# Last four steps of a dense layer taken token tile by token tile, and the last token chunk routed in two halves

### Which function is being tuned?

```python
x = attention(q, k, v, proj)          # 16 heads, head width 64; x is 1536 tokens x 512
h = x @ w_in                          # 512 -> 2048
g = np.where(h >= 1, h, np.where(h <= -1, 0.0, (h + 1) ** 2 / 4.0))
x = g @ w_out                         # 2048 -> 512, "second dense layer"
logits = x @ w_gate                   # 8 experts
noisy_logits = logits + np.log1p(np.exp(x @ w_noise)) * noise
top2 = np.argpartition(-noisy_logits, 2, axis=1)[:, :2]
# weights: softmax over the two chosen logits
for e in range(8):
    for k in range(2):
        mask = top2[:, k] == e
        h = np.maximum(x[mask] @ w1[e], 0.0)
        out[mask] += top2_w[mask, k, None] * (h @ w2[e])
```

### Which lines change?

The last chunk is routed in two halves ("phases" of two token tiles), so there are four phases: 4, 4, 2 and 2 tiles. Steps 44 to 47 of the second layer are not taken step by step. Their gates are kept in the half of the transposed-input buffer that the second chunk used, and the second layer then finishes token tile 0 over the four steps, then tile 1, 2 and 3. Between these, PE transposes tiles 8, 9 and 10 and makes the logits of 8 and 9. ACT, DVE and POOL follow that order. POOL also moves the scatters of the second chunk's four tiles from the steps of the third chunk to behind the last gate, and it no longer waits for the second layer before it loads the second half of expert 0's weights.

```diff
+    FIRST_T = [CH * c for c in range(NCH)] + [NT - CH // 2]
+    TILES = [b - a for a, b in zip(FIRST_T, FIRST_T[1:] + [NT])]
+    NPH = len(TILES)
+    BY_TILE = NCH * NF - 4
+    END = FIRST_T[NPH - 2]
...
+        def gates(op, m):
+
+            if m < BY_TILE:
+                return op[:, m % 2, :]
+            return (xTh if op is gTh else xTl)[:, 1, m - BY_TILE, :]
...
-            for ch in range(1, NCH):
-                for f in range(F_XT, NF):
-                    glue(NF * ch + f)
-                    if f < F_XT + CH:
-                        scatter(CH * (ch - 1) + f - F_XT)
-                if ch + 1 < NCH:
-                    with pool.Fori(NF * (ch + 1), NF * (ch + 1) + F_XT) as m:
-                        glue(m)
+            for f in range(F_XT, NF):
+                glue(NF + f)
+                if f < F_XT + CH:
+                    scatter(f - F_XT)
+            with pool.Fori(2 * NF, NCH * NF - 1) as m:
+                glue(m)
...
             pool.wait_ge(s_h_ready, NCH * NF)
             expert_hi(0, 0)
             expert_hi(0, 1)
-            pool.wait_ge(s_end_done, CH)
+            glue(NCH * NF - 1)
+            for t in range(CH, 2 * CH):
+                scatter(t)
             expert_hi(0, 2)
             expert_hi(0, 3)
-            for t in range(CH * (NCH - 1), NT):
+            for t in range(2 * CH, NT):
                 scatter(t)
...
             def act_gate(m):
                 act.wait_ge(s_gate_made, m + 1)
-                wait(act, s_l2_done, m - 1)
-                act.copy(gTh[:, m % 2, :], gate[:]).then_inc(s_gt_hi, 1)
+                if m < BY_TILE:
+                    wait(act, s_l2_done, m - 1)
+                act.copy(gates(gTh, m), gate[:]).then_inc(s_gt_hi, 1)
...
             end_copy(0)
+            r_copy(END)
+            r_copy(END + 1)
             end_copy(2)
-
-
-            for t in range(CH * (NCH - 1), NT):
-                r_copy(t)
-            softplus(NCH - 1)
-            act.wait_ge(s_diff_made, NCH)
+            softplus(NPH - 2)
+            r_copy(END + 2)
+            r_copy(END + 3)
+            softplus(NPH - 1)
+            act.wait_ge(s_diff_made, NPH)
...
+            end_copy(1)
             dve.wait_ge(raw_in[0][0], 16)
             dve.wait_ge(hi_in[0][0], 16)
             first_rest(0, QUARTER).then_inc(s_first_lo, 1)
-            choose(NCH - 1)
-            one_hots(NCH - 1)
-            positions(NCH - 1)
+            choose(NPH - 2)
+            one_hots(NPH - 2)
+            end_copy(3)
+            positions(NPH - 2)
+            choose(NPH - 1)
+            one_hots(NPH - 1)
+            positions(NPH - 1)
...
+            def layer2_tile(m, x):
+                f = m % NF
+                y = ps_s[:, x * BANK:(x + 1) * BANK]
+                hi, lo = gates(gTh, m)[:, x * P:(x + 1) * P], gates(gTl, m)[:, x * P:(x + 1) * P]
+                pe.matmul(y, hi, wout_h[:, f, :], start=(f == 0), stop=False)
+                pe.matmul(y, hi, wout_l[:, f, :], start=False, stop=False)
+                pe_last[0] = pe.matmul(y, lo, wout_h[:, f, :], start=False, stop=(f == NF - 1))
+
+            def layer2_end(x, tiles):
+                for m in tiles:
+                    pe.wait_ge(s_gt_lo, m + 1)
+                    layer2_tile(m, x)
+                if m == NCH * NF - 1:
+                    pe_last[0].then_inc(s_end_done, 1)
...
-                if m >= 2:
+                if 2 <= m < BY_TILE:
                     layer2(m - 2)
-            layer2(NCH * NF - 2)
-            layer2(NCH * NF - 1)
-
-
-            END = CH * (NCH - 1)
-            for x in range(CH - 1):
-                r_T(END + x)
+            layer2(BY_TILE - 2)
+            layer2(BY_TILE - 1)
+
+
+            tiles = range(BY_TILE, NCH * NF)
+            layer2_end(0, tiles)
+            layer2_end(1, tiles)
+            r_T(END)
+            layer2_end(2, tiles[:2])
+            r_T(END + 1)
             r_logits(END)
-            r_T(NT - 1)
-            for x in range(1, CH):
-                r_logits(END + x)
-            ranks(NCH - 1)
+            layer2_end(2, tiles[2:])
+            r_logits(END + 1)
+            layer2_end(3, tiles[:2])
+            r_T(END + 2)
+            layer2_end(3, tiles[2:])
+            r_logits(END + 2)
+            ranks(NPH - 2)
+            r_T(END + 3)
+            r_logits(END + 3)
+            ranks(NPH - 1)
```

More of the change, by code:

```diff
@@ L178, in build_program @@
         slot_of = mem("r_slot", C_, F32)
-        x2T_end = nc.alloc_sbuf_tensor_at("x2_T_end", [P, CH, KC, P], F32,
-                                          offset=first + T_AT + 3 * KC * BANK * 4)
+        x2T_end = nc.alloc_sbuf_tensor_at("x2_T_end", [P, CH, KC, P], F32, offset=first + T_AT)
         mem, _ = region(T_AT, T_AT + 2 * KC * BANK * 4)
@@ L364, in build_program, with phase_of, route_at, logits_of @@
         WARM = 60
-        logits = ps_o[:, 0:CH * 2 * NE].rearrange("p (t e) -> p t e", t=CH)
-        END_T = (ps_p, ps_b, ps_a, ps_p)
+        END_T = (ps_p, ps_a, ps_p, ps_a)
         block = ctx.enter_context(nc.Block())
+        def phase_of(t):
+            return max(c for c in range(NPH) if FIRST_T[c] <= t)
+        def gates(op, m):
+            if m < BY_TILE:
+                return op[:, m % 2, :]
+            return (xTh if op is gTh else xTl)[:, 1, m - BY_TILE, :]
+        def route_at(c):
+            return ps_b if c == NPH - 1 else ps_o
+        def logits_of(c):
+            return route_at(c)[:, 0:TILES[c] * 2 * NE].rearrange("p (t e) -> p t e", t=TILES[c])
         def due(g, ahead, *early):
@@ L641, in scatter @@
             def scatter(t):
-                pool.wait_ge(s_pos_made, t // CH + 1)
+                pool.wait_ge(s_pos_made, phase_of(t) + 1)
                 if t == 0:
@@ L820, in act_gate @@
                 act.wait_ge(s_gate_made, m + 1)
-                wait(act, s_l2_done, m - 1)
-                act.copy(gTh[:, m % 2, :], gate[:]).then_inc(s_gt_hi, 1)
+                if m < BY_TILE:
+                    wait(act, s_l2_done, m - 1)
+                act.copy(gates(gTh, m), gate[:]).then_inc(s_gt_hi, 1)
             def r_copy(t):
                 act.wait_ge(s_rt_ready, t + 1)
-                if t // CH < NCH - 1:
+                if t < END:
                     if t > 0:
@@ L830, in r_copy @@
                 else:
-                    to, ps = x2T_end[:, t % CH], END_T[t % CH]
+                    to, ps = x2T_end[:, t - END], END_T[t - END]
                 act.copy(to[:].rearrange("p c t -> p (c t)") if to is x2T else to.rearrange("p c t -> p (c t)"),
@@ L835, in softplus @@
             def softplus(c):
-                act.wait_ge(s_lg_ready, CH * (c + 1))
+                n = TILES[c]
+                act.wait_ge(s_lg_ready, FIRST_T[c] + n)
                 if c > 0:
                     act.wait_ge(s_diff_made, c)
-                act.activation(ez[:], logits[:, :, NE:], ACT.Exp).then_inc(s_exp_made, 1)
+                act.activation(ez[:, 0:n], logits_of(c)[:, :, NE:], ACT.Exp).then_inc(s_exp_made, 1)
                 act.wait_ge(s_exp_made, c + 1)
-                act.activation(nscale[:], ez[:], ACT.Ln, bias=1.0).then_inc(s_ln_made, 1)
+                act.activation(nscale[:, 0:n], ez[:, 0:n], ACT.Ln, bias=1.0).then_inc(s_ln_made, 1)
             def y_copy(ch):
@@ L1017, in gate_rest @@
                 dve.wait_ge(s_gt_hi, m + 1)
-                dve.tensor_tensor(gTl[:, m % 2, :], gate[:], gTh[:, m % 2, :].bitcast(F32), ALU.subtract).then_inc(s_gt_lo, 1)
+                dve.tensor_tensor(gates(gTl, m), gate[:], gates(gTh, m).bitcast(F32), ALU.subtract).then_inc(s_gt_lo, 1)
             def y_copy(ch):
@@ L1037, in choose @@
                 dve.wait_ge(s_ln_made, c + 1)
-                link(dve.tensor_tensor(nmul[:], nscale[:], noise_s[:, CH * c:CH * (c + 1), :], ALU.mult))
-                link(dve.tensor_tensor(noisy[:], nmul[:], logits[:, :, 0:NE], ALU.add))
-                for t in range(CH):
+                n, ts = TILES[c], slice(FIRST_T[c], FIRST_T[c] + TILES[c])
+                link(dve.tensor_tensor(nmul[:, 0:n], nscale[:, 0:n], noise_s[:, ts, :], ALU.mult))
+                link(dve.tensor_tensor(noisy[:, 0:n], nmul[:, 0:n], logits_of(c)[:, :, 0:NE], ALU.add))
+                for t in range(n):
                     last = dve.max(out=top8[:, t, :], in_=noisy[:, t, :])
@@ L1044, in one_hots @@
             def one_hots(c):
-                for t in range(CH):
+                n, ts = TILES[c], slice(FIRST_T[c], FIRST_T[c] + TILES[c])
+                for t in range(n):
                     last = dve.max_index(out=idx8[:, t, :], in_max=top8[:, t, :], in_values=noisy[:, t, :])
                 link(last)
-                ts = slice(CH * c, CH * (c + 1))
-                link(dve.tensor_copy(expert_of[:, :, ts].rearrange("p k t -> p t k"), idx8[:, :, 0:2]))
+                link(dve.tensor_copy(expert_of[:, :, ts].rearrange("p k t -> p t k"), idx8[:, 0:n, 0:2]))
@@ L1050, in one_hots @@
```

(79 more changed lines are left out.)

### What does the profiler show before the change?

The page is one execution under the profiler, slowest core; times in us unless marked ns, Lnnn a source line. Parts: engine busy times, 40 slices in busy tenths (PEclk is TensorE's granted clock), DMA queues, the critical chain, the costliest instruction groups (busy, mean ns, idle before and its releaser), DMA issues.

```text
span 967.8 us, 12932 instructions
## 1 busy us (share of the span) xinstructions
PE 903.4 (93%) x4196; PEld 714.1 (74%) x4197; DVE 361.3 (37%) x618; ACT 338.4 (35%) x511; POOL 367.5 (38%) x265
## 2 busy tenths in 40 slices
PE   7899999999999999999999966999999999999960
PEld 6566767676668888878887855888888888888850
DVE  4667766776612233223323251222222222222234
ACT  2345565666444344334433320222222222222210
POOL 2003333310116722225312437800530755765554
PEclk8899999999999999999999987999999999999985
DMA  4235454522119799995000197811843879796657
GB/s 91 63 80 135 120 137 118 131 58 50 43 25 291 225 291 291 290 290 160 29 1 1 66 341 234 294 43 42 286 138 129 305 260 349 259 345 223 203 164 266
DMA packets 161710, 166.17 MB, mean 172 GB/s; under 512 B 47908, under 2 KB 117124, under 8 KB 161672
## 3 DMA queue, kind: packets, MB, share of 16 engines
q1 hardware_dynamic: 132856, 96.27, 33.4%
q0 software_dynamic: 19968, 54.53, 17.8%
q10 hardware_dynamic: 8848, 14.88, 4.4%
HBM read 110.45 MB, written 51.95 MB: 168 GB/s over the span
## 4 chain that ended last, share of the span: by engine, by line
PE 87%; POOL 3%; issue 3%; DVE 3%; DMA 2%; ACT 1%; POOLq 0%; ACTq 0%; SPq 0%; DVEq 0%
PE ps_scores L1436 15%; PE ps_po L1460 15%; PE ps_po L1264 12%; PE ps_scores L1252 7%; PE ps_scores L1324 4%; PE ps_scores L1326 4%; PE ps_ab L1311 4%; PE ps_scores L1325 4%; PE ps_ab L1310 4%; PE ps_ab L1309 4%; PE ps_scores L1236 4%; PE ps_scores L1445 3%; PE ps_ab L1219 2%; PE ps_po L1423 1%; PE ps_ab L1210 1%
## 5 line engine op out<-in xcount | busy, mean ns | idle before, releaser
L586 POOL TENSOR_TENSOR w_lo<-w_raw,w_hi 128x2048 fp32r<-128x2048 f32 (+1 forms) x47 | 180.1, 3834 | 151.6 <-DMA w_hi<-in_moe_w_dram 48.2
L1264 PE MATMUL ps_po<-probs,v_sums 128*128 128x258 f32 (+1 forms) x384 | 142.0, 493 | 1.6 <-ACT o_sums L788 1.6
L639 POOL TENSOR_TENSOR h_gate<-h_quad,h_over 128x512 f32<-128x512 f32 x48 | 61.7, 1286 | 157.0 <-ACT h_quad L817 156.7
L958 DVE TENSOR_REDUCE row_max<-ps_scores 128x1 f32<-128x768 f32 x96 | 91.6, 956 | 73.5 <-PE ps_scores L1236 73.2
L1264 PEld LDWEIGHTS ps_po<-probs,v_sums 128*128 128x128 f32 x384 | 67.7, 192 | 60.7 <-issue 55.8
L1173 DVE TENSOR_SCALAR h_relu<-ps_scores 128x512 f32<-128x512 f32 x27 | 18.7, 691 | 244.5 <-PE ps_scores L1436 244.5
L776 ACT ACTIVATE probs<-ps_scores 128x768 f32<-128x768 f32 x96 | 77.7, 809 | 90.0 <-PE ps_scores L1252 90.0
L618 POOL TENSOR_TENSOR X_T<-o_sums,row_rinv 64x512 f32<-64x512 f32 (+1 forms) x32 | 34.9, 1109 | 151.5 <-DMA row_rinv<-rr_dram 151.4
L1460 PE MATMUL ps_po<-w_hi,h_T_hi 128*128 x216 | 87.2, 404 | 0.0
L1436 PE MATMUL ps_scores<-w_hi,x_T_hi 128*128 x216 | 85.3, 395 | 1.6 <-DVE x_T_lo L1168 1.6
L1018 DVE TENSOR_TENSOR gT_lo<-h_gate,gT_hi 128x512 fp32r<-128x512 f32 x48 | 33.2, 692 | 142.1 <-ACT gT_hi L822 142.1
(11 more groups left out here) (172 smaller groups left out, 1503.8 us busy)
## 6 DMA issues: line engine op xcount, KB each, us to landing
w_raw<-in_moe_w_dram SPq DMA_DIRECT2D x32, 1024.0 KB, 7.5
w_hi<-in_moe_w_dram POOLq DMA_DIRECT2D x32, 1024.0 KB, 7.3
rows_dram<-zero_row SPq DMA_DIRECT2D x1, 26624.0 KB, 96.2
done_dram<-zero_row SPq DMA_DIRECT2D x1, 7936.0 KB, 123.4
x_rows<-rows_dram ACTq DMA_DIRECT2D x29, 256.0 KB, 4.4
done_dram<-y_rows ACTq DMA_DIRECT2D x27, 256.0 KB, 2.3
w_hi<-in_moe_w_in_dram POOLq DMA_DIRECT2D x8, 512.0 KB, 4.7
w_raw<-in_moe_w_in_dram SPq DMA_DIRECT2D x8, 512.0 KB, 3.9
```

The lines of the kernel that those rows point to most:

```text
L586: return pool.tensor_tensor(w_lo[:, slot, bass.ds(at, n)], w_raw[:, slot, bass.ds(at, n)], w_hi[:, slot, bass.ds(at, n)].bitcast(F32), ALU ...
L958: dve.reduce_max(mx[:, h % 2, t:t + 1], s_bank(s), AX_X).then_inc(s_max_made, 1)
L1264: ins = pe.matmul(ps_po[:, at:end], VS[:, n % 2, c, :], Pf[:, g % 3, at:end], start=(c == 0), stop=(c == QT - 1))
```

### What were the times without the change?

| what | value |
|---|---|
| median of the timed runs | 964.54 us |
| the profiled execution's own time | 969.54 us |
| its span in the trace | 967.8 us |
| PE busy | 903.4 us (93%) |
| POOL busy | 367.5 us (38%) |
| granted TensorE clock, mean | 0.965 |
| last matmul of the second dense layer ends | 565.47 us |
| first transpose of expert block 0 | 595.08 us |
| expert blocks, from 597.74 us | PE without a gap |

### What did the forecast say?

The last chunk's routing and its eight scatters were taken to bound the kernel between dense layers and expert blocks. Gains of 3.4 + 1 + 2 = 6.4 us gave 958.2 us, range 954.6 to 962.2.

### Faster or slower?

The kernel now needs 0.93% more time.

The changed kernel took 974.07 us (median of 4 runs, 971.99 to 975.03) against 963.5 us for the kernel before (4 runs): a ratio of 1.0093, 95% interval 1.0073 to 1.0114. It is 10.6 us slower. The forecast was 958.2 us.

What follows compares the result with a forecast made beforehand.

Steps and rivals of the forecast that it cites:

- The trap named in advance: Full DMA engines: moved scatters and later expert 0 weights make last scatters land later, about 968 us; slower by over 0.3%: 0.06.
- PE waits for the last gate: Second layer's end: four gate steps of 4.2 us behind 2.7 us first-layer steps make PE wait 1.8 us for gate 47.
- scatters' issue ends earlier: POOL before the expert blocks: four of eight scatters move ahead, so the last ends at 582 instead of 585.4, 3.4 us.
- shorter landing of the last scatter: Before block 0: the last scatter lands in less than the 7.0 us of before, gaining another 1 us.
- block 0's first 24 matmuls at a higher clock: PE at block 0: less idling after warming returns most of 2.9 us on 24 matmuls that took 8.37 us; counted 2.

### Why was the prediction wrong?

**The main cause.** The forecast was a faster kernel, 958.2 us; the changed one took 974.07. Its loss over the kernel before, 10.6 us, comes from one tiny operation on VectorE (DVE in the rows), a 128x8 multiply and add on a routing table, that lasted 14.04 us instead of 0.16 because the three splits of expert 0's weights on GpSimd (POOL in the rows) fell on it. A split makes the low part of the weights, raw minus high, from SBUF to SBUF; the three take 13.40 us. The operation began 0.61 us before them, beside the issue of the last scatter, and ended with the last of them (592.20 and 592.17 us). With the splits alone held back until the routing tables were made, the operation took 0.16 us again and the kernel 958.48 us, 15.6 us less than the changed kernel and 5.5 us less than the 964.01 us of the kernel before. That lies near the forecast, but of another kernel, and in part by luck, as the table below shows.

**The step that failed: what the moved scatters let loose.** The prediction reckoned the scatters' issue on GpSimd to end 3.4 us earlier, took the landing of the last one as what block 0 would wait for, as before, and let that gain reach PE. What follows the scatters on GpSimd, and what VectorE does then, it put at nothing without a word. The splits stand behind the scatters in GpSimd's order, so they came earlier too, while VectorE's tables came later, since the second half of the chunk is routed after the first. Counted from the start of gate step 44 on ACT ("gate 44", at 541.01 us before, 536.81 in the changed kernel and 538.67 with the splits held back), the last table was made at 42.3 us in the kernel before and the splits began at 44.5: 2.2 us apart. In the changed kernel the last scatter ends at 41.9 and the splits begin at 42.0; undisturbed, with the splits held back, the last table comes at 45.3. The 2.2 us of clearance had become 3.3 us of overlap, and that cost a stall of 14. The rows for it were in the trace of before: the operation that later stalled, the end of VectorE's tables, and GpSimd's next work after its last scatter.

```profile
579.69 0.16 DVE L1134 TENSOR_SCALAR tab_hend<-r_sums 128x8 int32<-128x8 f32 x1
...
583.08 0.18 DVE L1163 TENSOR_TENSOR mix_by_order<-r_mix_pick 128x24 f32<-128x24 f32 x1
...
585.47 13.44 POOL L586 TENSOR_TENSOR w_lo<-w_raw,w_hi 128x2048 fp32r<-128x2048 f32 x3
```

**How the stall reached the end.** `tab_end`, the VectorE operation behind the stalled one, announces the tables that say which rows each expert block takes. ACT's load of block 0's rows waits for that, and so do PE's 60 warming transposes, whose results nothing uses. The rows of block 0 were in SBUF by about 596.3 us, where GpSimd's wait for their load ends, but PE took them at 601.8, after 9.59 us of warming. With the splits held only until that announcement, and not until the later tables, a stall of 14.00 us fell on the operation right behind `tab_end` and came through by another way: VectorE made the low part of block 0's input late, and the kernel took 968.96 us.

**The trap named in advance was another.** The way to a slower kernel that the prediction named was a late landing of the scatters in crowded DMA queues, about 968 us. The direction was right, the mechanism not: in the changed kernel the last scatter landed 5.3 us after its issue began, where it had been 7.01 before, and the DMA share is 0.02 from 582 to 585 us and 0.00 up to 592.2. Nothing was late there.

**The terms of the sum, measured with the splits held back.**

| term | forecast | measured |
|---|---|---|
| PE waits for the last gate (within the 3.4 us) | 1.8 us | 1.21 us (1.20 in the changed kernel) |
| scatters' issue ends earlier | 3.4 us | 2.4 us (42.0 against 44.4 us from gate 44) |
| shorter landing of the last scatter | 1 us | none (6.97 against 7.01 us) |
| from that landing to block 0's first matmul | no term | 0.45 us less (5.81 against 6.26 us) |
| block 0's first 24 matmuls at a higher clock | 2 us | 2.65 us (5.72 against 8.37 us) |
| sum | 6.4 us | 5.5 us (964.01 - 958.48) |

Block 0 began 2.88 us earlier from gate 44 than before, and 2.88 + 2.65 = 5.53 us, as much as the medians gained (the interval of that ratio to the kernel before, 0.9916 to 0.9957, allows 4.1 to 8.1 us). So the path through the scatters was read rightly once the stall was out of the way, but two terms came out too large and two too small; that these errors partly cancel, and that the kernel before measured 0.5 us less than the 964.54 us the forecast started from, is luck. PE idled 6.9 us between the warming and block 0 before and 1.09 us with the splits held back; the granted clock was 0.50 in the first half of the 24 matmuls before, and 1.00 in all of them with the splits held back. 0.50 is the lower of the clock's two levels, 1.2 GHz.

**What the traces don't fully cover.** Between the changed kernel and the one with the splits held back the medians differ by 15.6 us. The two profiled executions, the fastest of the one and the slowest of the other, differ by 11.0 us (971.99 and 960.98), and their first matmuls of block 0 lie 11.4 us apart (603.92 and 592.52), so these two agree. The rest of the 15.6 us I take for spread between executions: the two traces differ by 1.9 us up to gate 44 already, with a granted clock of 0.93 and 0.86 in the first 50 us. Against the kernel before, the traces from gate 44 to the end of block 0's first 24 matmuls show a loss of 7.8 us (72.86 against 65.10), the medians 10.6. The profiled execution before, 969.54 us, was slower than every timed one, so spread may be the reason here too. Both are argued, not shown.

### What carries over to other kernels?

Before moving work ahead on GpSimd, read what stands behind it on that engine and what VectorE will be doing then; an engine that gets done earlier begins its next long instruction earlier. A tiny operation that lasts many times as long as its neighbours, and ends with an instruction of another engine, may well be a wait that the page books as busy time: here VectorE's busy time rose from 361.3 to 377.2 us. One semaphore that held GpSimd's splits until VectorE's short chain was over was worth 15.6 us against the changed kernel; the splits ended at 597.78 us with it, and from the first matmul of block 0 to the end PE's trace shows no wait for them.

### What did the runs show of the hardware?

- A VectorE operation on 128x8 elements with constants (a multiply, or a multiply and add), SBUF to SBUF, was held for as long as GpSimd worked from SBUF to SBUF: 14.04 us in the changed kernel, 14.00 us two operations later with the splits held only until the tables were announced, and 8.77 us in the kernel before with two unused operations put beside the second and third split. The other of these two, a sum over the same tile, took 0.16 us beside the second split. The Trainium skill, page "SBUF — State Buffer", section "Who interferes with whom", states that VectorE and GpSimd share a pair of ports under an exclusive lock, that `copy`, `cast` and `tensor_scalar` can take it in their two-port modes, and that `tensor_reduce` never does on trn2. These traces agree on which operation was held (8.77 us) and which was not (0.16 us); whether the held one ran in a two-port mode, no run shows.
- The wait did not end with one GpSimd instruction. The three splits last about 4.5 us each, and the operation came through only when the last of the three was over; in the kernel before, with two left, it waited for both.
- The issue of an indirect DMA on GpSimd does it too, on a small scale. With the splits held back, `r_done_row` (128x8, a multiply) took 0.41 us and ended at 580.68, the issue of the last scatter at 580.71. A cast on 128x8 (`r_sums`) took 0.28 to 0.39 us in all five traces and ended 0.03 us before the issue beside it each time (576.41 and 576.44 in the kernel before). Not every such operation is caught: in the kernel before, `r_done_row` began 0.49 us into an issue and took 0.16 us. What decides it the runs don't show.
- The other way round, one scatter's issue took 2.24 us instead of 0.97 in the changed kernel, while VectorE's own split of 2.28 us ran (558.46 to 560.74), and 2.26 and 2.22 us at the same place with the splits held until the announcement and until all tables were made. The issue just before it, which the split's first part overlaps too, took 0.97 us. The chain of waits that ended last doesn't hold it.
